# First layers of experts 1 to 3 in seven half-size products a pair of row blocks

**Profiler page.** How to read it: one execution, slowest core, us unless ns; L and a number is a source line. 1 busy time by engine, 2 the same in 40 slices (tenths; PEclk the granted TensorE clock), 3 DMA queues, 4 the chain that set the end, 5 groups by cost and what they waited for, 6 DMA issues and landing times.

```text
span 898.9 us, 12972 instructions
## 1 busy us (share of the span) xinstructions
PE 890.7 (99%) x4440; PEld 766.5 (85%) x4440; DVE 377.5 (42%) x735; ACT 287.1 (32%) x590; POOL 371.1 (41%) x366
## 2 busy tenths in 40 slices
PE   8999999999999999999999999999999999999998
PEld 6999999999888888888888888888888888888886
DVE  7888889889312121212021221212121212855563
ACT  6888889889311111101010101010111111322222
POOL 7378754564462057502066401167220388411110
PEclk9999999999999999999999999999999999999999
DMA  6776667752340002200012100022100022000001
GB/s 195 182 210 194 163 177 201 194 146 65 92 188 0 0 23 93 70 0 0 0 47 93 47 0 0 0 69 73 45 0 0 0 70 71 12 23 18 18 24 47
DMA packets 25163, 64.05 MB, mean 71 GB/s; under 512 B 5441, under 2 KB 7617, under 8 KB 25001
## 3 DMA queue, kind: packets, MB, share of 16 engines
q1 hardware_dynamic: 23064, 58.53, 22.6%
q10 hardware_dynamic: 2064, 5.11, 2.3%
HBM read 36.80 MB, written 3.31 MB: 45 GB/s over the span
## 4 chain that ended last, share of the span: by engine, by line
PE 97%; DVE 1%; DMA 0%; ACT 0%; issue 0%; SPq 0%; DVEq 0%
PE bank L1094 10%; PE bank L1095 10%; PE bank L1108 10%; PE bank L1096 10%; PE bank L1107 10%; PE bank L1109 10%; PE bank L1047 8%; PE bank L1024 7%; PE bank L1035 7%; PE bank L1129 2%; PE bank L1127 2%; PE bank L1161 2%; PE bank L1128 2%; PE bank L1160 2%; PE bank L1159 2%; PE bank L1008 2%
## 5 line engine op out<-in xcount | busy, mean ns | idle before, releaser
L901 DVE SCALAR_TENSOR_TENSOR g_lo<-bank,g_hi 128x512 fp32r<-128x512 f32 x96 | 66.4, 692 | 344.3 <-ACT g_hi L733 344.3
L733 ACT ACTIVATE g_hi<-bank 128x512 fp32r<-128x512 f32 x96 | 57.5, 598 | 456.9 <-PE bank L1096 456.9
L562 POOL TENSOR_TENSOR y_acc<-y_acc,y_part 128x512 f32<-128x512 f32 x48 | 60.9, 1305 | 268.7 <-DVE y_part L907 268.7
L839 DVE TENSOR_TENSOR pt_lo<-bank,pt_hi 128x384 fp32r<-128x384 f32 x192 | 97.3, 549 | 2.4 <-ACT pt_hi L666 2.4
L832 DVE TENSOR_SCALAR_CACHE_REDUCE masked<-bank 128x768 f32<-128x768 f32 x96 | 91.7, 956 | 14.2 <-PE bank L1024 7.5
L657 ACT ACTIVATE prob<-masked,row_min 128x768 f32<-128x768 f32 x96 | 90.1, 939 | 9.0 <-issue 5.3
L666 ACT ACTIVATE pt_hi<-bank 128x384 fp32r<-128x384 f32 x192 | 84.1, 491 | 26.8 <-PE bank L1035 26.8
L1035 PE MATMUL bank<-ident,prob 128*128 128x128 f32 x576 | 79.0, 272 | 0.4 <-DVE pt_lo L839 0.2
L1094 PE MATMUL bank<-x_hi,wa_hi 128*128 x192 | 74.8, 390 | 0.0
L1096 PE MATMUL bank<-x_hi,wa_lo 128*128 x192 | 74.7, 389 | 0.0
L1107 PE MATMUL bank<-g_hi,wa_hi 128*128 128x512 f32 x192 | 74.7, 389 | 0.0
(11 more groups left out here) (148 smaller groups left out, 1688.7 us busy)
## 6 DMA issues: line engine op xcount, KB each, us to landing
w_raw<-weights_in SPq DMA_DIRECT2D x40, 512.0 KB, 3.4
q_hihi<-q_hi SPq DMA_DIRECT2D x30, 192.0 KB, 4.0
k_raw<-k_t SPq DMA_DIRECT2D x8, 384.0 KB, 4.8
v_raw<-v_in SPq DMA_DIRECT2D x8, 384.0 KB, 5.0
rec_wide<-rec_rows SPq DMA_DIRECT2D x16, 192.0 KB, 3.4
p_all<-p_rows SPq DMA_DIRECT2D x1, 3072.0 KB, 10.7
out<-o_buf SPq DMA_DIRECT2D x12, 256.0 KB, 2.0
k_himask<-k_hi SPq DMA_DIRECT2D x15, 192.0 KB, 4.2
```

Source lines behind the costliest of these rows:

```text
L839: dve.tensor_tensor(pt_lo[:, m % PT, :], turned(m), f32(pt_hi[:, m % PT, :]), ALU.subtract).then_inc(pt_lo_done, 1)
```

**Timings so far.**

| what | before |
|---|---|
| median of three runs | 902.67 us (901.61 to 903.18) |
| profiled execution | 901.05 us |
| its span | 898.9 us |
| TensorE matmul (PE) busy | 890.7 us, 99% of the span |
| TensorE weight load (PEld) busy | 766.5 us, 85% |
| VectorE (DVE) busy | 377.5 us, 42% |
| GpSimd (POOL) busy | 371.1 us, 41% |
| ScalarE (ACT) busy | 287.1 us, 32% |
| granted TensorE clock, mean | 1.00 |

**Computes.**

```python
# attention of 16 heads over 768 rows gives x (1536 x 512), then
def moe(x, domain_probs, w1, w2):          # 4 experts, 512 -> 1024 -> 512
    p = domain_probs / (domain_probs.sum(-1, keepdims=True) + 1e-09)
    out = 0
    for e in range(4):
        h = np.maximum(x @ w1[e], 0.0)     # first layer of expert e
        out += p[:, e:e + 1] * (h @ w2[e]) # second layer of expert e
    return out
# ... and then a softmax-gated layer with a norm: 512 -> 1024 -> 512
```

**Change tried.** For experts 1 to 3 the first layer is computed for two blocks of hidden rows (a pair, p = 0 to 3) at once. The pair's weights (256 of the 512 inputs by 128 rows, four blocks a11, a12, a21, a22) and the chunk's tokens (256 inputs by 256 tokens, b11 to b22) form a 2 by 2 block product, which is done by Winograd's form of Strassen's scheme: seven products of 256 columns in place of eight. VectorE computes the weights' sums (`w_forms`) and, once in expert 0, those of the tokens (`x_forms`), which go to DRAM and come back by chunk (`load_forms`, about 3.7 MB a chunk). The seven products are put together again between matmuls by ScalarE copies (`pair_hi`) and VectorE additions (`pair_lo`); two `down` blocks of the previous pair stand between the products. The rings of g shrink from four to two; the probabilities are loaded by chunk; the loops over experts and chunks are unrolled. Expert 0 keeps `up`, `down` and their order. The core of the diff:

```diff
+HC = TC // 2
+YR = 4
+GR = 2
+FORM = 4 * HC
+FORMS = 7
+XC = 2 * DB * TC
+XSPLIT = FORMS * FORM
...
-            g_hi = sb("g_hi", [P, 4, TC], F32R, moe)
-            g_lo = sb("g_lo", [P, 4, TC], F32R, moe)
-            y_part = sb("y_part", [P, DB, TC], F32, moe)
+            p_now = sb("p_now", [P, TC], F32, moe)
+            g_hi = sb("g_hi", [P, GR, TC], F32R, moe)
+            g_lo = sb("g_lo", [P, GR, TC], F32R, moe)
+            s_hi = sb("s_hi", [P, FB // 2, 3, HC], F32R, moe)
+            s_lo = sb("s_lo", [P, FB // 2, 3, HC], F32R, moe)
+            c_even = sb("c_even", [P, TC], F32, moe)
+            c_odd, u1, u2, form_a, form_b, form_c = (sb(name, [P, HC], F32, moe) for name in
+                                                     ("c_odd", "u1", "u2", "form_a", "form_b", "form_c"))
+            y_part = sb("y_part", [P, YR, TC], F32, moe)
             y_acc = sb("y_acc", [P, DB * N_TOK], F32, moe)
...
+            for piece in range(FB + 2, (E_N + 1) * FB):
+                e, f = (piece - 2) // FB, (piece - 2) % FB
+                if 1 <= e < E_N:
+                    sp.wait_ge(w_step, w_forms_of(e, f // 2) + W_FORM)
+                piece_load(piece, piece % 2)
...
+            def next_pieces(e, scaled):
+                for p in range(FB // 2):
+                    for f in (2 * p, 2 * p + 1):
+                        up_piece(e, f)
+                    for f in (2 * p, 2 * p + 1):
+                        down_piece(e, f, scaled)
+                    if p == 2 and not scaled:
+                        add_y(e, 2)
...
+            def load_p(n):
+
+                if n >= 1:
+                    act.wait_ge(y_scaled, 4 + DB * n)
+                    act.dma_start(p_now[:], p_row(n)).then_inc(p_loaded, 16)
+
+            def load_forms(use):
+
+                if use >= (E_N - 1) * NC:
+                    return
+                if use < 2:
+                    act.wait_ge(h_full, FB * (use + 2))
+                else:
+                    act.wait_ge(form_full, EVENTS * (FB // 2) * (use - 1))
+                act.wait_ge(forms_out[use % NC], 16 * 6)
+                for r in range(2):
+                    act.wait_ge(stage_out[r], 16 * (use % NC + 1))
+                split, base = (FORMS - 2) * FORM, use % 2 * XSPLIT
+                rest = form_tail[:] if use % 2 else x_all[:, split:XSPLIT]
+                act.dma_start(f32(x_all[:, base:base + split]), x_rows[use % NC, :, 0:split]).then_inc(slot_in[use % 2], 16)
+                act.dma_start(f32(rest), x_rows[use % NC, :, split:]).then_inc(slot_in[use % 2], 16)
+
+            def hidden_hi(n):
                 for f in range(FB):
                     act.wait_ge(h_full, FB * n + f + 1)
-                    act.wait_ge(g_used, FB * n + f + 1)
-                    act.activation(g_hi[:, f % 4, :], bank[:, f % 4, :], ACT.Relu).then_inc(g_hi_done, 1)
+                    act.wait_ge(g_used, 4 + FB * n + f - GR + 1)
+                    act.activation(g_hi[:, f % GR, :], bank[:, f % 4, :], ACT.Relu).then_inc(g_hi_done, 1)
+                    if f == 3:
+                        load_p(n)
+                    if n == NC - 1 and f == 0:
+                        load_forms(0)
+
+            def pair_hi(n, q, p):
+
+                even, odd = 2 * p, 2 * p + 1
+                act.wait_ge(form_full, EVENTS * q + 1)
+                act.wait_ge(c11_done, q + 1)
+                act.activation(u1[:], bank[:, p % 2, 0:HC], ACT.Copy).then_inc(u1_done, 1)
+                act.wait_ge(form_full, EVENTS * q + 3)
+                act.wait_ge(c12_done, 1 + q)
+                act.activation(u2[:], bank[:, p % 2, 0:HC], ACT.Copy).then_inc(u2_done, 1)
+                act.wait_ge(g_lo_done, FB * n + even + 4)
+                act.activation(c_odd[:], bank[:, 3, 0:HC], ACT.Copy).then_inc(w5_done, 1)
+                if p == 0:
+                    load_forms(n - NC + 1)
+                act.wait_ge(c12_done, 1 + q + 1)
+                act.activation(g_hi[:, even % GR, :], c_even[:], ACT.Relu).then_inc(g_hi_done, 1)
+                act.wait_ge(c22_done, q + 1)
+                act.wait_ge(g_used, 4 + FB * n + odd - GR + 1)
+                act.activation(g_hi[:, odd % GR, HC:TC], c_odd[:], ACT.Relu)
+                act.wait_ge(form_full, EVENTS * q + 6)
+                act.activation(g_hi[:, odd % GR, 0:HC], bank[:, p % 2, 0:HC], ACT.Relu).then_inc(g_hi_done, 1)
+
+            for c in range(NC):
+                hidden_hi(c)
+            for e in range(1, E_N):
+                for c in range(NC):
+                    for p in range(FB // 2):
+                        pair_hi(NC * e + c, pair_of(e, c, p), p)
+                        if p == 1:
+                            load_p(NC * e + c)
...
+            def hidden_lo(n, f):
+                dve.wait_ge(g_hi_done, FB * n + f + 1)
+                dve.scalar_tensor_tensor(out=g_lo[:, f % GR, :], in0=bank[:, f % 4, :], scalar=0.0,
+                                         in1=f32(g_hi[:, f % GR, :]), op0=ALU.max, op1=ALU.subtract).then_inc(g_lo_done, 1)
+
+            def scale_y(n, d):
+                dve.wait_ge(g_used, 4 + FB * n + FB)
+                dve.wait_ge(p_loaded, 16 * (n + 1))
+                dve.wait_ge(y_added, DB * n + d + 1)
+                dve.tensor_tensor(y_part_of(n, d), bank[:, Y0 + d, :], p_now[:],
+                                  ALU.mult).then_inc(y_scaled, 1)
...
+            def w_forms(e, p, part):
+
+                base = w_forms_of(e, p)
+                a11, a12, a21, a22 = (w_raw[r][:, k * HC:(k + 1) * HC] for r in range(2) for k in range(2))
+                s1 = [w_block(w, 2 * p + 1, 0) for w in (w_hi, w_lo)]
+                s2, s3, s4 = ([s[:, p, form, :] for s in (s_hi, s_lo)] for form in range(3))
+                a, b, d = form_a[:], form_b[:], form_c[:]
+                if part == 0:
+                    for r in range(2):
+                        dve.wait_ge(w_in_sem[r], 16 * (FB // 2) * e + 16 * (p + 1))
+                    if e == 1:
+                        dve.wait_ge(h_full, FB * (NC - 1) + 2 * p + 2)
+                        for r in range(2):
+                            dve.wait_ge(stage_out[r], 16 * NC)
+                    else:
+                        dve.wait_ge(form_full, EVENTS * (pair_of(e - 1, NC - 1, p) + 1))
+                    if base:
+                        dve.wait_ge(w_step, base)
+                    dve.tensor_tensor(a, a21, a22, ALU.add).then_inc(w_step, 1)
+                    dve.tensor_tensor(d, a11, a21, ALU.subtract).then_inc(w_step, 1)
+                    dve.wait_ge(w_step, base + 1)
+                    dve.tensor_tensor(b, a, a11, ALU.subtract).then_inc(w_step, 1)
+                    dve.tensor_copy(s1[0], a).then_inc(w_step, 1)
+                    dve.wait_ge(w_step, base + 2)
+                    dve.tensor_copy(s3[0], d).then_inc(w_step, 1)
+                    dve.wait_ge(w_step, base + 3)
+                    dve.tensor_copy(s2[0], b).then_inc(w_step, 1)
+                    dve.wait_ge(w_step, base + 4)
+                    dve.tensor_tensor(s1[1], a, f32(s1[0]), ALU.subtract).then_inc(w_step, 1)
+                else:
+                    dve.wait_ge(w_step, base + 7)
+                    dve.tensor_tensor(a, a12, b, ALU.subtract).then_inc(w_step, 1)
+                    dve.tensor_tensor(s3[1], d, f32(s3[0]), ALU.subtract).then_inc(w_step, 1)
+                    dve.tensor_tensor(s2[1], b, f32(s2[0]), ALU.subtract).then_inc(w_step, 1)
+                    dve.wait_ge(w_step, base + 8)
+                    dve.tensor_copy(s4[0], a).then_inc(w_step, 1)
+                    dve.wait_ge(w_step, base + 11)
+                    dve.tensor_tensor(s4[1], a, f32(s4[0]), ALU.subtract).then_inc(w_step, 1)
+
+            def forms_in(n, p, pause):
+
+                e, c = n // NC, n % NC
+                if c == 0:
+                    return {(0, 1): (e, 2, 0), (1, 0): (e, 2, 1), (2, 0): (e, 3, 0), (2, 1): (e, 3, 1)}.get((p, pause))
+                if c == NC - 1 and p in (1, 3) and e + 1 < E_N:
+                    return e + 1, p // 2, pause
+                return None
+
+            def pair_lo(n, q, p):
+
+                even, odd = 2 * p, 2 * p + 1
+                first = p == 0
+                forms = [forms_in(n, p, pause) for pause in range(2)]
+                dve.wait_ge(form_full, EVENTS * q + 2)
+                dve.wait_ge(u1_done, q + 1)
+                dve.wait_ge(g_lo_done, FB * n + even + 3)
+                dve.tensor_tensor(c_even[:, 0:HC], bank[:, 2, 0:HC], u1[:], ALU.add).then_inc(c11_done, 1)
+                if forms[0]:
+                    w_forms(*forms[0])
+                dve.wait_ge(form_full, EVENTS * q + 4)
+                dve.wait_ge(w5_done, q + 1)
+                dve.tensor_tensor(c_odd[:], bank[:, p % 2, 0:HC], c_odd[:], ALU.add).then_inc(c22_done, 1)
+                if first:
+                    scale_y(n - 1, 0)
+                if forms[1]:
+                    w_forms(*forms[1])
```

(217 more changed lines are left out.)

96 lines of the change are left out of this document (70 added, 26 removed).

**Effect.** Run time went up by 1.3%.

The kernel became slower: 914.35 us (912.85 to 915.13, four runs) against 902.68 us before, a ratio of 1.0129 (95% interval 1.0111 to 1.0146). The profiled execution took 912.85 us with a span of 911.0 us, 12.1 us more than before.

A forecast was written before the change was run, and what follows sets the result against it. TensorE was taken to bound the kernel: 902.7 - 16 (matmuls saved) + 7 (first-chunk gaps) + 1.5 (entering expert 1) = 895 us, or 896 us with a few short gaps more; range 887 to 912 us.

The forecast's parts named there:

- TensorE bounds the stage, and the seven products save 16 us: Expert stage: matmuls follow without a gap; per pair 5.44 us before, 5.00 us after, saving 16 us over 36 pairs.
- Ordinary pairs run without a gap: Handoff from sixth product to next pair's first copy: about 2.4 us, needed after 2.9 us, so no gap.
- In the first pair of each expert's first chunk the seven weight operations delay the next addition: 7 us: VectorE's 2.9 us of weight operations ahead of that addition: 2.3 us of gap, 7 us over three experts.
- Entering expert 1 costs 1.5 us: At expert 1's start TensorE waits 1.5 us for the last relu and its low part; the ring of two frees late.
- Nothing else adds much: Beyond the summed terms, a few short gaps more were allowed, taking 895 us to 896 us.
- The rival: Every pair's handoffs miss by 0.5 us or more, GpSimd or loads slowing VectorE: 22 us, about 917 us; slower: chance 0.28.
- Loads stay hidden: Loads of 3.7 MB have some 38 us each, so they add no time.

**Why the prediction was wrong.**

The forecast was 896 us, faster; measured were 914.35 us, against 902.68 us before. The main cause of the outcome is that TensorE lost 25 us in ten places to waits and to the lower clock behind some of them, of which the forecast had seen a third, and that the largest group of them, 9.2 us, comes from VectorE's weight operations standing still while GpSimd splits weights. With GpSimd's splits held back until those operations were done, and nothing else changed, the kernel took 905.45 us in place of 914.35, and these gaps vanished; with two further edits to the order of work (seven weight operations moved behind a pair's last scaling, four of GpSimd's additions spread between its splits) it took 893.74 us, 0.9911 (0.9894 to 0.9928) of the kernel before, which took 901.72 us beside it.

- *TensorE bounds the stage, and the seven products save 16 us.* The mechanism was right, the size a fifth too large: a pair that nothing holds up takes 10.52 us against 10.88, which makes 13.0 us. The pitch of a 256-column matmul was taken as 0.119 us and is 0.120; and a down block behind short products takes 2.75 us, not 2.72. Thirty-six times 0.08 us is the difference.
- *Ordinary pairs run without a gap.* Right: 27 of 36 pairs show none, though the slack was put at a few tenths of a microsecond.
- *In the first pair of each expert's first chunk the seven weight operations delay the next addition: 7 us.* The place was right, and 7.9 us were measured, 2.6 us each, but the size came out by luck. The forecast priced four operations at 0.51 us and three at 0.29, 2.9 us together. Six of them took 0.41 or 0.28 us, less than that, and one took 1.5 us, standing still behind GpSimd's addition to y_acc; that made 3.05 us. Without this one the addition would have come 0.3 us late and not 1.4, an estimate from the times of these rows that no run tests alone. With the operations moved behind the pair's last scaling the kernel took 908.29 us, and 0.8 to 1.0 us a time was left in a later pair.
- *Entering expert 1 costs 1.5 us.* Right: 1.47 us.
- *Nothing else adds much ("a few short gaps more").* This is the step that failed. The forecast looked only for places where VectorE has too many operations ahead of one that TensorE needs, and priced an operation at 0.29 to 0.51 us everywhere. The twelve weight operations in the second pair of the last chunk of experts 1 and 2 were left out of the sum, with no reason given; at its prices they come to about 5.2 us. But GpSimd splits the next expert's weights in that very pair, and there single operations take 1.5 us: the twelve took 9.8 us, and the gaps were 4.7 and 4.5 us. With GpSimd's splits held back the twelve took 4.8 us, and there was no gap.
- *The rival (GpSimd slows VectorE, every pair misses, 917 us)* had the cause but spread it over all pairs: 27 of 36 lose nothing, and the loss lies in the few where weight operations meet GpSimd's. That its time came out close is luck, since 6.0 us were lost in the gated layer.
- *The end of the expert stage was not looked at*, the second part of the same failed step, worth 6.0 us. In the kernel before, GpSimd began its last splits about 10 us into the last chunk and was done in time. After the change four additions wait for scalings that now stand in the next chunk's first pair, the splits begin at 15.7 us, and the first hidden rows wait 4.2 us for the last; behind that wait the lower clock cost another 1.6 us. With these additions spread between the splits, where GpSimd had stood idle for loads, the wait was 1.2 us, and the rest of the kernel from there took 151.9 us in place of 156.4.
- *Loads stay hidden.* Right for the tokens' 3.7 MB: no wait of PE names them.

**What to carry to other kernels.**

When work is moved onto VectorE, look at what GpSimd does at the same moment, not at how busy each is over the span: two engines at 60% and 41% of the span collided through most of a pair. A price read in one stretch of a trace need not hold in another: 0.41 us here became 1.5. Place operations with two SBUF inputs in stretches where GpSimd is idle or, as here, let one wait for the other; the wait brought no gap in the pairs behind it, since GpSimd had the time. And an operation that an engine off the path does "later" should be followed to its last user: a shift of 5 us at the start of a serial chain of loads and splits came out as a gap of 4.2 us nearly 40 us on.

**What the runs showed of the hardware.**

- An addition of 128x256 float32 elements on VectorE with both inputs in SBUF took 0.41 us alone and up to 1.5 us beside GpSimd; with one input in PSUM it took 0.41 us either way. It did not share, it stopped. Of the 96 additions and subtractions of the weight sums in the changed kernel's profile 60 took 0.41 to 0.43 us; the other 36 took 0.62 to 1.52 us, and every one of them ended 0.27 to 0.28 us behind the end of a GpSimd operation. Casts from SBUF were held up too: 38 of 48 took 0.27 to 0.29 us, the other ten 0.49 to 1.38 us, and these ended 0.14 to 0.15 us behind one. GpSimd was slower as well: its rounding of 128x512 elements took 0.79 us at 460.77 and 0.62 us in the kernel that held the splits back until VectorE was done.
- A gap can cost more than its length. From PE's timeline after, behind the 4.2 us wait in the gated layer:

```profile
767.14 0.50 PE L1477 MATMUL bank<-wb_hi,x_all 128*128 128x512 f32 x1 [4.23 <-POOL wb_lo L664]
...
768.72 0.63 PE L1479 MATMUL bank<-wb_hi,x_all 128*128 128x512 f32 x1
769.15 0.63 PE L1477 MATMUL bank<-wb_hi,x_all 128*128 128x512 f32 x1
...
772.06 0.39 PE L1479 MATMUL bank<-wa_hi,x_all 128*128 128x512 f32 x1
```

  Its start-to-start distance is 0.43 us for a while, where 0.23 us is usual: TensorE ran at 1.2 in place of 2.4 GHz, and the mean granted clock from 767.14 to 771.60 us was 0.62. The nine matmuls between 767.94 and 771.59 us took 3.65 us in place of 2.04, so 1.6 us were added to the wait. It also happened behind the two waits of 1.84 and 0.53 us in the third pair of the last chunk of expert 1, where the window just behind them shows a clock of 0.50:

```profile
471.50:474.30 2.80, 2.77 (x10) 2.48 (x11) 0.85 (x3) 0.66 (x2) 0.88 (x2) 0.50 0.91 336
```

  Behind two gaps of 1.29 and 0.54 us it did not in the changed kernel's profile (clock 1.00 over the pair), while in the kernel with four of GpSimd's additions spread between its splits the same place in expert 3, with gaps of 1.29 and 0.53 us, lost 3.9 us in place of 2.6 at a clock of 0.88. In the kernel with all three edits, where nearly all gaps are gone, the mean clock was 1.00.
- A matmul of 256 columns has a pitch of 0.120 us and one of 512 columns 0.227 us, so halving the columns leaves 53% of the time; of the 12.5% that seven products save, 7% of the products' time was left (5.04 against 5.44 us a pair).
